# The last tile's three blocks of a linear attention and two-MoE kernel get their own banks and buffers, and a new order behind the last chunk

### Which function is being tuned?

```python
# 1: gated linear attention, 32 heads, 768 steps, head size 48
state = alpha[t] * state + outer(k[t], v[t]);  y[t] = q[t] @ state
# 2: x is y as 3072 tokens x 384
h = x @ w_in                                   # 384 -> 2048
g = (a0 + a1*h + a2*h*h + a3*h*h*h) / (1 + |b0|*|h| + |b1|*h*h + 1e-6)
x = g @ w_out                                  # 2048 -> 384
# 3
h = x @ w_in                                   # 384 -> 1024, called z below
e = exp(h - max(h)); solu = h * e / (sum(e) + 1e-9)
ln = (solu - mean) / sqrt(var + 1e-6) * g_ln
out = ln @ w_out                               # 1024 -> 384, called y below
```

### Which lines change?

The three blocks of the last tile no longer share places. Block 22 takes the third bank of `acc_ps` for y, and a part of `x` for lnT. Block 23 takes both banks of `h_ps` for z, and another part of `x` for lnT; its y stays in `y_ps`. `h_ps` and `x` belong to the second MoE, whose last chunk is over by then. Block 21 keeps z_ps, lnT and y_ps. The waits tied to sharing are left out or loosened for blocks 22 and 23, and `LAST_STEPS` is new. No arithmetic instruction is added or removed.

```diff
...
-        LAST_STEPS = [[3, 4, 4, 5, 5, 6, 6, 7, 7, 8, 8, 9, 8, 9],
...
+        LAST_STEPS = [[3, 3, 3, 3, 4, 5, 5, 6, 6, 6, 6, 7, 6, 8],
...
         def z_of(i, s, stage):
 
-            return acc_ps[:, 0:2, :] if beside(i, s, stage) else z_ps[:]
+            return {1: acc_ps[:, 0:2, :], 2: h_ps[:]}.get(last_block(i, s, stage), z_ps[:])
+
+        def y_of(i, s, stage):
+
+            return acc_ps[:, 2, 0:DM] if last_block(i, s, stage) == 1 else y_ps[:, 0:DM]
...
+        def lnT_of(i, s, stage):
+
+            j = last_block(i, s, stage)
+            if j in (1, 2):
+                return x[:, j - 1].rearrange("p z c t -> p (z c t)")[:, 0:2 * F2].rearrange("p (z f t) -> p z f t", z=2, f=FC2)
+            return lnT[:]
...
-                            if hb == 0:
-                                pe.wait_ge(ysb_ready, t + 1)
+                            j = last_block(i, s, stage)
+                            if hb == 0 and j != 1:
+                                pe.wait_ge(ysb_ready, t if j == 2 else t + 1)
...
-                                if not (i_is(i, 1) and j == 0):
-
-                                    ahead = 2 if i_is(i, NT) and j > 0 else 0
-                                    pe.wait_ge(lnT_ready, 2 * t - 1 + nb - ahead)
+                                if not (i_is(i, 1) and j == 0) and not (i_is(i, NT) and j > 0):
+
+                                    pe.wait_ge(lnT_ready, 2 * t - 1 + nb)
...
-                                if not (i_is(i, 1) and t == 0):
+                                if not (i_is(i, 1) and t == 0) and last_block(i, s, SPLIT) not in (1, 2):
                                     act.wait_ge(y_ready, t)
...
-                            if not (i_is(i, 1) and t == 0):
+                            if not (i_is(i, 1) and t == 0) and last_block(i, s, SOLU) not in (1, 2):
                                 dve.wait_ge(squares_done, t)
...
```

More of the change, by code:

```diff
@@ L909, in block_at, with last_block @@
             return None if found is None else found[0] * TB + found[1]
-        def beside(i, s, stage):
+        def last_block(i, s, stage):
             tile, j = block_in(i, s, stage)
-            return i_is(tile, NT - 1) and j == 1
+            return j if i_is(tile, NT - 1) else None
         def z_of(i, s, stage):
-            return acc_ps[:, 0:2, :] if beside(i, s, stage) else z_ps[:]
+            return {1: acc_ps[:, 0:2, :], 2: h_ps[:]}.get(last_block(i, s, stage), z_ps[:])
+        def y_of(i, s, stage):
+            return acc_ps[:, 2, 0:DM] if last_block(i, s, stage) == 1 else y_ps[:, 0:DM]
         def solu_of(i, s, stage):
-            return work[:].rearrange("p a b t -> p (a b t)")[:, 0:F2] if beside(i, s, stage) else solu[:]
+            return work[:].rearrange("p a b t -> p (a b t)")[:, 0:F2] if last_block(i, s, stage) == 1 else solu[:]
+        def lnT_of(i, s, stage):
[3 more added lines that the diff above has]
+            return lnT[:]
         def rounds(eng, body):
@@ L988, in last_product @@
                             pe.wait_ge(lnT_ready, 2 * t + 1 + hb)
-                            if hb == 0:
-                                pe.wait_ge(ysb_ready, t + 1)
+                            j = last_block(i, s, stage)
+                            if hb == 0 and j != 1:
+                                pe.wait_ge(ysb_ready, t if j == 2 else t + 1)
                             for fc in range(4 * hb, 4 * hb + 4):
                                 for n, (wz, xz) in enumerate(PARTS):
-                                    mm = nc.tensor.matmul(y_ps[:, 0:DM], lnT[:, xz, fc, :], w4[:, wz, fc, :],
+                                    mm = nc.tensor.matmul(y_of(i, s, stage), lnT_of(i, s, stage)[:, xz, fc, :], w4[:, wz, fc, :],
                                                           start=(fc == 0 and n == 0), stop=(fc == FC2 - 1 and n == 2))
@@ L1089, in body @@
                                 act.wait_ge(t_ready, 2 * t + hb + 1)
-                                if not (i_is(i, 1) and t == 0):
+                                if not (i_is(i, 1) and t == 0) and last_block(i, s, SPLIT) not in (1, 2):
                                     act.wait_ge(y_ready, t)
-                                nc.scalar.activation(lnT[:, HI, hb * 4:hb * 4 + 4, :],
+                                nc.scalar.activation(lnT_of(i, s, SPLIT)[:, HI, hb * 4:hb * 4 + 4, :],
                                                      z_of(i, s, SPLIT)[:, hb, :].rearrange("p (f t) -> p f t", f=4),
@@ L1277, in body @@
                                 dve.wait_ge(lnhi_done, 2 * t + hb + 1)
-                                nc.vector.tensor_tensor(lnT[:, LO, hb * 4:hb * 4 + 4, :],
+                                nc.vector.tensor_tensor(lnT_of(i, s, SPLIT)[:, LO, hb * 4:hb * 4 + 4, :],
                                                         z_of(i, s, SPLIT)[:, hb, :].rearrange("p (f t) -> p f t", f=4),
-                                                        lnT[:, HI, hb * 4:hb * 4 + 4, :].bitcast(F32),
+                                                        lnT_of(i, s, SPLIT)[:, HI, hb * 4:hb * 4 + 4, :].bitcast(F32),
                                                         ALU.subtract).then_inc(lnT_ready, 1)
@@ L1286, in body @@
                             dve.wait_ge(shift_ready, t + 1)
-                            nc.vector.scalar_tensor_tensor(out=ysb[:], in0=y_ps[:, 0:DM], scalar=sm(GAIN), in1=shift[:],
+                            nc.vector.scalar_tensor_tensor(out=ysb[:], in0=y_of(i, s, OUT), scalar=sm(GAIN), in1=shift[:],
                                                            op0=ALU.mult, op1=ALU.add).then_inc(ysb_ready, 1)
```

4 lines of the change are left out of this document (2 added, 2 removed).

### What did one profiled run look like?

One profiled execution on the slowest core, in us unless ns is written; L12 is line 12 of the kernel. 1 busy time (PEld: TensorE's weight loads), 2 busy tenths in 40 slices (PEclk: granted clock), 3 DMA queues, 4 the chain that ended last, 5 costly groups with the idle time before them and its releaser, 6 DMA issues.

```text
span 825.2 us, 16275 instructions
## 1 busy us (share of the span) xinstructions
PE 790.0 (96%) x5378; PEld 732.0 (89%) x5378; DVE 689.7 (84%) x1248; ACT 607.7 (74%) x1258; POOL 313.2 (38%) x376
## 2 busy tenths in 40 slices
PE   5999999989889999999999999999999999999986
PEld 4777777789789999999999999999999999999975
DVE  4889999789999888898888988898889888898642
ACT  5778788688877876788677867787777877688432
POOL 4999986422213332233232323223232332233201
PEclk9999999999999999999999999999999999999998
DMA  8899998410000010001000100100000000000000
GB/s 177 203 233 243 236 234 187 109 45 1 29 2 1 11 40 10 1 11 38 10 0 10 38 10 0 38 10 10 10 29 10 10 10 10 1 11 10 11 10 29
DMA packets 113174, 42.96 MB, mean 52 GB/s; under 512 B 101616, under 2 KB 110960, under 8 KB 113136
## 3 DMA queue, kind: packets, MB, share of 16 engines
q1 hardware_dynamic: 110336, 33.04, 16.8%
q0 software_dynamic: 2800, 9.45, 4.0%
HBM read 33.04 MB, written 9.44 MB: 51 GB/s over the span
## 4 chain that ended last, share of the span: by engine, by line
PE 71%; DVE 15%; ACT 8%; issue 3%; DMA 1%; SPq 1%; POOL 0%; PEld 0%; DVEq 0%; ACTq 0%; PEldq 0%; POOLq 0%
PE h_ps L1011 17%; PE acc_ps L1037 17%; PE y_ps L993 13%; PE z_ps L1056 12%; DVE chunks_bp L453 2%; PE chunks_y L299 2%; PE chunks_y L307 2%; PE z_ps L1066 2%; DVE work L1256 2%; DVE rec L1248 2%; DVE den L1244 2%; DVE chunks_att L495 1%; PE chunks_ring L291 1%; ACT rec L1145 1%; ACT g_hi L1135 1%
## 5 line engine op out<-in xcount | busy, mean ns | idle before, releaser
L1195 POOL TENSOR_TENSOR g_lo<-work,g_hi 128x384 fp32r<-128x384 f32 x128 | 130.8, 1022 | 401.5 <-ACT g_hi L1135 401.5
L1011 PE MATMUL h_ps<-x,w 128*128 (+1 forms) x1143 | 224.8, 340 | 5.8 <-DVE work L1266 4.2
L1037 PE MATMUL acc_ps<-g_hi,w 128*128 128x384 f32 x768 | 218.4, 338 | 2.3 <-POOL g_lo L1195 2.3
L1011 PEld LDWEIGHTS h_ps<-x,w 128*128 128x128 f32 x1143 | 200.5, 188 | 12.2 <-DVE work L1266 8.4
L1037 PEld LDWEIGHTS acc_ps<-g_hi,w 128*128 128x128 f32 x768 | 141.2, 188 | 2.8 <-POOL g_lo L1195 2.8
L1107 ACT ACTIVATE h<-h_ps 128x384 f32<-128x384 f32 x128 | 61.7, 482 | 98.9 <-PE h_ps L1011 98.7
L1037 PE MATMUL acc_ps<-g_lo,w 128*128 128x384 f32 x384 | 129.6, 338 | 0.0
L993 PE MATMUL y_ps<-w,lnT 128*128 128x384 f32 x576 | 111.1, 343 | 2.7 <-DVE ysb L1287 2.7
L1261 DVE SCALAR_TENSOR_TENSOR den<-h,ncoef,den 128x384 f32<-128x384 f32 x128 | 78.8, 616 | 39.8 <-ACT den L1110 38.5
L993 PEld LDWEIGHTS y_ps<-w,lnT 128*128 128x128 f32 x576 | 104.2, 192 | 4.9 <-DVE lnT L1278 3.0
L1056 PE MATMUL z_ps<-w,x 128*128 128x512 f32 x414 | 104.4, 397 | 3.3 <-DVE lnT L1278 3.3
(11 more groups left out here) (118 smaller groups left out, 1147.6 us busy)
## 6 DMA issues: line engine op xcount, KB each, us to landing
work<-in_alpha_dram SPq DMA_DIRECT2D x32, 144.0 KB, 3.4
chunks_xin<-in_q_dram SPq DMA_DIRECT2D x32, 144.0 KB, 3.3
chunks_xin<-in_k_dram SPq DMA_DIRECT2D x32, 144.0 KB, 3.6
chunks_vin<-in_v_dram SPq DMA_DIRECT2D x16, 288.0 KB, 4.5
wstage<-in_moe_w_in_dram POOLq DMA_DIRECT2D x9, 512.0 KB, 5.2
attention_out<-solu SPq DMA_DIRECT2D x32, 144.0 KB, 3.4
out_dram<-ysb SPq DMA_DIRECT2D x24, 192.0 KB, 1.8
x<-attention_out SPq DMA_DIRECT2D x7, 576.0 KB, 3.9
```

The source lines that it names most:

```text
L1011: mm = nc.tensor.matmul(h_ps[:, s % 2, 0:TT], w1[:, wz, kc, s * P:(s + 1) * P], xs[:, xz, kc, :], start=(n == 0), stop=(n == 3 * KC - 1))
L1037: mm = nc.tensor.matmul(acc_ps[:, dc, 0:TT], w2[:, wz, f, dc * P:(dc + 1) * P], rhs, start=(f == 0 and n == 0), stop=(f == FC1 - 1 and n = ...
L1195: nc.gpsimd.tensor_tensor(g_lo[:, 1 - o, :], gate[:, 1 - o, :], g_hi[:, 1 - o, :].bitcast(F32), ALU.subtract).then_inc(glo_done, 1)
```

### How fast was the old version?

| what | value |
|---|---|
| device time, median of 3 runs (lowest to highest) | 826.54 us (825.82 to 828.16) |
| device time of the profiled execution | 826.95 us |
| span in the profile, first to last instruction | 825.2 us |
| mean granted TensorE clock over the span | 0.996 of full speed |
| busy: PE, PEld, DVE, ACT, POOL | 96%, 89%, 84%, 74%, 38% |

### What happened to the run time?

The edit saved 1.4% of the run time.

The changed kernel takes 814.47 us (median of 4 runs, 812.89 to 815.70) against 826.18 us before (4 runs, 823.34 to 828.16). The ratio is 0.986, with a 95% interval of 0.9826 to 0.9894: 11.7 us less. A second set of 4 runs gave 816.63 us and 0.9883 (0.9818 to 0.9947). The profiled execution, one of the first set, took 815.70 us at a span of 814.0.

What follows compares the result with a forecast made beforehand. PE was taken as the bound, busy 96% of the span. Without waits its tail groups sum to 25.74 to 25.98 us, a gain of 11.6, so the median was forecast at 814.9 us, range 813.4 to 818.0.

Steps and rivals of the forecast that it cites:

- The sum of PE's groups: Tail on PE from z of 22: without waits, at clock 1.00, its groups take 25.74 to 25.98 us.
- The stops and the clock: PE's tail: gain of 11.6 us, 7.77 from three stops (0.98, 4.10, 2.69), the rest from the slower clock.
- The narrow place: Turn of block 23: ready at 800.69 us, PE comes to it at 801.05, slack 0.36 us.
- fall of the clock: Rival, tail: clock falls once anyway, at the turn of 23 if late; costs 1.53 us, giving 816.4; chance 0.09.
- new wait: Rival, ACT's queue between turns of 22 and 23: a new wait replaces the old, 815.5 to 820.6 us; chance 0.06.
- nothing slower: Rival, tail: clock falls early and stays low without pauses, up to 840.6 us, slower than before; chance 0.03.

Runs made afterwards that it cites:

- lnT shared: Changed kernel with all three last-tile blocks using the one lnT again and ACT waiting for the y of the block before; 824.38 us, ratio 0.9968.
- lengthening ACT's queue: Changed kernel with the exponential of block 23 one step later, so ACT takes the squares of 22 first; 817.53 us, ratio 0.9861.
- the kernel with the stop filled: Changed kernel with the one lnT shared again, plus 36 discarded identity transposes on PE ahead of the turn of 23; 821.29 us, ratio 0.9921.
- the old order with the late output: Changed kernel with the old table of steps, but the output of block 21 one step later (10 for 9); 815.58 us, ratio 0.9854.

### Why was the prediction right?

**The sum of PE's groups.** Predicted were 25.74 to 25.98 us from z of 22 to the end of the last y; measured are 25.95 to the output behind it. The turns were nearest to 0.79 (792.15 - 791.36), which makes the sum 25.74. The other 0.21 lies in the groups of 24, which took 4.29 to 4.30 from start to start where I had 4.20, and in z of 23 with 4.27 (796.42 - 792.15) instead of 4.20; the last y took 4.42 to its output instead of 4.47. The tail is the fair test. That the median of the first set, 814.47 us, lies only 0.4 from the 814.9 predicted is partly luck, since the second set gave 816.63; both lie in the range.

**The stops and the clock.** The mechanism named, that a copy on ACT waited for the y of the block before with exponential and solu behind it, is shown: with lnT shared the 4.10 comes back to the hundredth, and with the kernel before and its own lnT alone it is gone. The gain of 11.54 us in the tail was put at 11.6. The profiled span fell by 11.2, since this profile reached the tail 0.29 us later. One part of the split was misread: beside the stops (7.77), I gave all the rest, 3.8 us, to the slower clock. The rows of before give the clock 3.17: 0.94 at the turn (1.97 - 1.03), 0.70 and 1.53 at the two y (5.17 and 6.00 - 4.47), all three with windows at 0.50. The other 0.60 is the overlap of neighbouring groups (in the changed kernel z of 22 ends at 785.06 + 4.35 = 789.41 and y of 20 starts at 789.25), which is lost at a stop: there the turn of 21 counts its full 1.03 and not 0.79, and each of two y 4.47 and not 4.29, before the clock is counted.

**The narrow place.** The slack at the turn of 23 was put at 0.36; the changed kernel's own rows give 0.44 (801.50 - 799.77 - 1.29), and lengthening ACT's queue 0.40. The 0.08 more is y of 21, which kept PE for 4.29 us and not 4.20.

**What the prediction passed over.** It computed that the output of 21 would be done at 801.9 and the turn of 23 would start at 801.05, and it took the way from copy to turn (4.00 us, with solu at its end) over from before, without asking what DVE has in front of that solu. On DVE the output of 21 stood ahead of the solu of 23 in the old order. Had it stayed there, the turn would have been 2 us late. The sum was right because the new table moves that row, which the prediction neither listed nor priced; in that it was lucky. So it gave no share to the order. The runs do: new places with the old order bring 9.41 us of the tail, the one row brings the other 2.13. For the same reason my expectations for the old order with new places and for lnT alone were too good by 2 us.

**The rivals.** In both profiles of the changed kernel the tail has no fall of the clock, no new wait and nothing slower. The fall at a turn was a guess of mine, and no run shows one: in the changed kernel the windows of all three turns are at 1.00. In the kernel with the stop filled the clock stayed at 1.00 through 36 transposes in a row (4.09 us), and it was at 0.50 behind the same stop left empty. That holds for a clock that is already up.

**A better version.** None was found. The changed kernel and the old order with the late output both run the tail as PE's work without a gap, and what is behind it (output and store, 814.0 - 811.01 = 2.99 us) was not tried.

### What carries over to other kernels?

When a wait goes, walk every engine's queue again with the new times, not only the engine that waited: an instruction that used to be done early (here an output on DVE) can become the one that stands in front of the critical work. Test buffers and order apart; here the order alone made the tail 3.8 us longer and the buffers alone left 2.1 us, and only one row of the order mattered. For a change at the end of a program, measure the stretch from a fixed instruction to the last output: without stops it came out the same to 0.01 us in two profiles, where the whole time spread by several. Where PE stops in that stretch, take more than one profile, since the clock can fall in one execution and not in the next (0.50 and 1.00 behind the same stop of 2.25 us here).

### What was unexpected about the hardware?

- The granted clock stayed at 1.00 through a stop of 4 us that was filled with transposes (36 of them, 4.09 us, one profile). Behind the same stop left empty, 4.10 us, it was at 0.50 in all three profiles.
- The same stop can cost nothing or 1.5 us. Behind the stop of 2.24 to 2.27 us at about 235 us the clock was at 0.50 in six of thirteen profiles of kernels with the same program up to there, and stayed at 1.00 in the other seven.
- The length of the last stop alone doesn't say whether the clock falls. In the tails it stayed at 1.00 behind all stops of up to 1.85 us, and was at 0.50 behind those of 2.69, 2.72 and (empty) 4.10 us. But in the attention stage of the changed kernel it was at 0.50 from 50 us on, behind stops of no more than 0.79 us (up to 47.32) and 1.08 us (up to 49.92).
- Kernels with the same program up to there reached the loop of the second MoE between 163.5 and 170.2 us. The later ones (165.88 us and more, the others up to 165.88) are those in which the clock fell to 0.50 in the attention stage; what made it fall there was not tested.
